# The passage from a chunked delta-rule attention to a mixture of experts, rebuilt, together with the kernel's start and its filler matmuls

## The diff under test

The routing batches in the attention become (0, 7), (7, 9) and (9, 11), each one chunk sooner; for the third only the picks are made there. Its ranks (four tiles) are added at the start of the block behind, and only the last two tiles are routed there. Their rows stand ahead of an expert's other rows, so that the start of each region no longer depends on them. The attention no longer waits for its scatters, the first expert's weights are loaded during chunk 8, their split is cut in four pieces, and the first experts' tile is loaded in the routing block. The cleared tail rows are written in chunks 9 to 11.

At the start 16 identity products run ahead of the first keys, `WARM` goes from 24 to 10, the groups of 8 products become 5, GpSimd's large memsets come after the third normalised key, and half of the first inverse is loaded by ScalarE's queue.

```diff
-    BATCHES = ((0, 7), (7, 9))
+    BATCHES = ((0, 7), (7, 9), (9, 11))
@@ sync, attention
-                if c >= 0:
+                if c == 8:
+                    for dst, src in first_weights:
+                        sp.dma_start(dst, src).then_inc(raw0_loaded, 16)
+                if c >= 9:
@@ gpsimd, attention
-            for i in range(2):
-                nc.gpsimd.memset(inv[i][:, :, :, :], 0.0).then_inc(blocks_zeroed, 1)
...
+            pool.wait_ge(kn_ready, 3)
+            for i in range(2):
+                nc.gpsimd.memset(inv[i][:, :, :, :], 0.0).then_inc(blocks_zeroed, 1)
...
-            for b, (lo, hi) in enumerate(BATCHES):
+            for b, (lo, hi) in enumerate(BATCHES[:2]):
...
-            pool.wait_ge(scattered, 16 * 2 * TA)
@@ scalar, attention
+                if c == -1:
+                    act.wait_ge(inv_out, 16)
+                    inverse_half_in(act, 0, 1)
                 if c >= 0:
                     copy_u(c, x0_mm, u0_ready)
+                b = batch_at(c, 0)
+                if b is not None:
...
+                    nc.scalar.activation(t2, t1, ACT.Exp, scale=-1.0).then_inc(exp_out, 1)
+                    act.wait_ge(exp_out, b + 1)
+                    nc.scalar.activation(t1, t2, ACT.Ln, bias=1.0).then_inc(ln_out, 1)
+                if c >= 0:
                     copy_u(c, x1_mm, u_ready)
@@ tensor, attention
-            FILL, WARM = 4, 24
+            FILL, WARM = 5, 10
             pe.wait_ge(made, 6)
+            fill(16, YB + 1, True)
             for c in range(FIRST, NCH):
...
                 elif c >= 0:
-                    fill(2 * FILL, YB + 1, True)
+                    fill(FILL, YB + 1, True)
+                if batch_at(c, 1) is not None:
+                    batch_ranks(batch_at(c, 1))
...
                 elif c == -1:
-                    fill(2 * FILL, YB + 1, True)
+                    fill(FILL, YB + 1, True)
+                elif there(c + 1):
+                    pe.wait_ge(gx_ready, BP * c)
+                    fill(FILL, GB, True)
@@ mixture, routing block
-    TA = NT - 3 * BP
+    TS, TA = NT - 3 * BP, NT - BP
+    WP = 4
@@ sync
+                sp.wait_ge(table_ready, 1)
+                row = sp.value_load(table[0:1, ROW:ROW + 1], min_val=0, max_val=E * region_rows - TE)
+                sp.wait_ge(scattered, 16 * 2 * NT)
+                sp.dma_start(xin[:, :, :], xs[bass.ds(row, TE), :].rearrange("(r p) d -> p r d", p=P)).then_inc(x_loaded, 16)
@@ gpsimd
+                for b, (lo, hi) in enumerate(((TS, TA), (TA, NT))):
+                    for x in range(2):
+                        pool.wait_ge(xslots_ready, 2 * b + x + 1)
+                        for t in range(lo, hi):
+                            pool.indirect_dma_start(xs, bass.IndirectOffsetOnAxis(ap=rt[f"xslot{x}"][:, t:t + 1], axis=0),
+                                                    xall[:, t * DM:(t + 1) * DM], None).then_inc(scattered, 16)
@@ scalar
+                nc.scalar.activation(warm[:, :], warm[:, :], ACT.Exp)
...
+                split(0, WP // 2)
...
+                split(WP // 2, WP)
@@ vector
+                dve.wait_ge(ranks_done, 1)
+                src, last = ranks(nc, rt, E, TS, TA, bank[3], link)
+                link(last)
+                slots_to_rows(TS, TA, 0)
...
                 magnitude(nc, rt, E, TA, NT).then_inc(exp_in, 1)
+                split(0, 1)
...
+                slots_to_rows(TA, NT, 2)
...
+                V.tensor_copy(table[:, ROW:ROW + MALL], tf[:, 1, :]).then_inc(table_ready, 1)
+                split(1, WP)
```

More of the change, by code:

```diff
@@ L113, in slots_of, with attention @@
     return nc.vector.tensor_copy(dst[:, lo:hi], r["slotf"][:, lo:hi])
-def attention(nc, dims_of, q, k, v, beta, gate, noise, img_k, img_i, xs, ys, xall, ident, rt, region_rows):
+def attention(nc, dims_of, q, k, v, beta, gate, noise, img_k, img_i, xs, ys, xall, ident, rt, region_rows, raw, raw0_loaded, first_weights, scattered):
     B, H, S, D, E = dims_of
@@ L271, in load_q, with inverse_half_in @@
             eng.dma_start(qT[x % 3][:, :, :], q[x]).then_inc(q_in[x % 3], 16)
+        def inverse_half_in(eng, x, half):
+            for blk in range(NBK):
+                at = C * half + BK * blk
+                wide = 2 * BK if blk % 2 == 0 else BK
+                eng.dma_start(inv[x % 2][at:at + BK, :, :, BK * blk:BK * blk + wide].rearrange("t u m s -> t (u m) s"),
+                              bass.AP(img_i.tensor, (2 * blk + half) * U * 4 * BK * BK,
+                                      [[2 * BK, BK], [2 * BK * BK, 2 * U], [1, wide]])).then_inc(inv_in[x % 2], 16)
         STEPS = 2 * BK
@@ L315, in inverse_blocks_in @@
             def inverse_blocks_in(x):
[L316 to L322, removed]
+                for half in range(1 if x == 0 else 2):
+                    inverse_half_in(sp, x, half)
             load_k(sp, 0)
@@ L452, in _ @@
                     squares(c + 4)
+                if c == -1:
+                    act.wait_ge(inv_out, 16)
+                    inverse_half_in(act, 0, 1)
                 if c >= 0:
                     copy_u(c, x0_mm, u0_ready)
+                b = batch_at(c, 0)
+                if b is not None:
+                    lo, hi = (BP * t for t in BATCHES[b])
+                    t1, t2 = rt["t1"][:, lo:hi, :], rt["t2"][:, lo:hi, :]
+                    act.wait_ge(exp_in, b + 1)
+                    nc.scalar.activation(t2, t1, ACT.Exp, scale=-1.0).then_inc(exp_out, 1)
+                    act.wait_ge(exp_out, b + 1)
+                    nc.scalar.activation(t1, t2, ACT.Ln, bias=1.0).then_inc(ln_out, 1)
+                if c >= 0:
                     copy_u(c, x1_mm, u_ready)
@@ L539, in _ @@
             for c in range(FIRST, NCH):
[L540 to L544, removed]
                 if c >= 0:
@@ L563, in _ @@
                             magnitude(nc, rt, E, BP * BATCHES[r][0], BP * BATCHES[r][1]).then_inc(exp_in, 1)
+                    b = batch_at(c, 1)
+                    if b is not None:
+                        lo, hi = (BP * t for t in BATCHES[b])
+                        at = BP * 2 * E
+                        dve.wait_ge(ranks_mm, b + 1)
+                        V.tensor_copy(rt_bank[:, 2 * lo * E:2 * hi * E], banks[GB + 1][:, at:at + 2 * (hi - lo) * E]).then_inc(ranks_ready, 1)
                     dve.wait_ge(x0_mm, BP * c + 2)
@@ L604, in _ @@
                         dve.wait_ge(noise_in, 16)
-                        rt_link(V.tensor_scalar(rt["region"][:, :], rt["iota8"][:, :], float(region_rows), None, ALU.mult))
+                        rt_link(V.tensor_scalar(rt["region"][:, :], rt["iota8"][:, :], float(region_rows), 256.0, ALU.mult, ALU.add))
                         rt_link(V.memset(rt["carry"][:, :], 0.0))
@@ L623, in _, with logits_taken @@
             QUARTERS = [(h, b, a) for pair in (((0, 0), (1, 1)), ((0, 1), (1, 0))) for h in range(H) for b, a in pair]
+            def logits_taken(c):
+                wait(pe, lg_ready, c)
+                wait(pe, ranks_ready, sum(hi + 1 <= c for lo, hi in BATCHES))
             def k_state(c):
@@ L686, in turn_k @@
                 wait(pe, t32_ready, x - 2)
-                wait(pe, ranks_ready, sum(hi + 2 <= x - 3 for lo, hi in BATCHES))
                 for hg in range(HG):
@@ L698, in k_k @@
                 wait(pe, gx_ready, BP * (x - 3))
-                wait(pe, lg_ready, x - 3)
+                logits_taken(x - 3)
                 for h, bp, half in QUARTERS:
@@ L709, in k_q @@
                 wait(pe, gx_ready, BP * (x - 2))
-                wait(pe, lg_ready, x - 2)
+                logits_taken(x - 2)
                 for h, bp, half in QUARTERS:
@@ L728, in merge_left @@
                 pe.wait_ge(g16_ready, x + 1)
-                wait(pe, ranks_ready, sum(hi + 2 <= x - 1 for lo, hi in BATCHES))
                 pe.wait_ge(kT_ready, HG * min(x + 2, NCH - 1) + 2)
@@ L755, in turn_y @@
                 pe.wait_ge(pt_ready, BP * min(m + 3, NCH))
-                wait(pe, lg_ready, m)
+                logits_taken(m)
                 for bp in range(BP):
@@ L778, in batch_ranks @@
                 rhs = rt["both"][:, lo:hi, :].rearrange("p t e -> p (t e)")
-                mm(banks[TB + 1][:, 0:n], rt["before"][:, :], rhs, start=True, stop=True)
-                mm(banks[TB + 1][:, n:2 * n], rt["ones"][:, :], rhs, start=True, stop=True).then_inc(ranks_mm, 1)
+                at = BP * 2 * E
+                mm(banks[GB + 1][:, at:at + n], rt["before"][:, :], rhs, start=True, stop=True)
+                mm(banks[GB + 1][:, at + n:at + 2 * n], rt["ones"][:, :], rhs, start=True, stop=True).then_inc(ranks_mm, 1)
             pe.wait_ge(made, 6)
+            fill(16, YB + 1, True)
             for c in range(FIRST, NCH):
@@ L820, in _, with mixture @@
                 elif c == -1:
-                    fill(2 * FILL, YB + 1, True)
+                    fill(FILL, YB + 1, True)
                 if there(c + 1):
                     couple(c + 1)
```

(117 more changed lines are left out.)

33 lines of the change are left out of this document (12 added, 21 removed).

## The computation

```python
# 1 attention: B=4, H=8, S=768, D=48; state per head is 48x48
k_n = k / (norm(k) + 1e-6)
for t in range(S):
    y[t] = q[t] @ state
    state += beta[t] * outer(k_n[t], v[t] - k_n[t] @ state)
# 2 experts: E=8, F=1024, two experts for each token
logits = x @ w_gate
noisy = logits + log1p(exp(x @ w_noise)) * noise
top2 = two largest of noisy; weights = softmax over those two
out[token] += weight * relu(x @ w1[e]) @ w2[e]      # for both experts
# 3 dense: h = x @ w_in (384 -> 2048)
out = (h * clip(h + 3, 0, 6) / 6) @ w_out
```

## Where the time went without the edit

| what | value |
|---|---|
| median of three timed runs | 1397.73 us (1396.15 to 1407.59) |
| the profiled execution | 1385.98 us, span 1384.2 us |
| busy in the span | PE 91%, DVE 34%, ACT 26%, POOL 31% |
| granted clock, 360 to 390 us | 0.50, PE busy 5.28 of 30 us |
| PE waits, 250 to 430 us: experts' first tile for DMA / first transposes behind the attention / second rank matmuls | 29.2 / 14.3 / 5.5 us |
| PE waits for the picks of the first batch, ahead of `before` matmuls at 279.24 | 2.07 us |
| PE waits at the start, ahead of L691 / L702 | 10.0 / 10.5 us |
| k_k of the first chunk (12.59) / of the second (18.27) | 3.32 / 1.91 us |
| DVE L520 at 7.16, while POOL clears `inv` / at 11.93 | 1.25 / 0.17 us |
| eight identity products at 48.62 / 296.25 | 2.02 / 2.02 us |
| one indirect DMA of POOL, busy / from one to the next | 0.96 / 1.26 us |

### Its profile

How to read it: one execution, slowest core, us unless ns; L and a number is a source line. 1 busy time by engine, 2 the same in 40 slices (tenths; PEclk the granted TensorE clock), 3 DMA queues, 4 the chain that set the end, 5 groups by cost and what they waited for, 6 DMA issues and landing times. The chain is left out here.

```text
span 1384.2 us, 33702 instructions
## 1 busy us (share of the span) xinstructions
PE 1256.6 (91%) x14504; PEld 1195.2 (86%) x14505; DVE 470.2 (34%) x1066; ACT 359.6 (26%) x726; POOL 430.6 (31%) x526
## 2 busy tenths in 40 slices
PE   3998999999409999999899999994999999999998
PEld 3888888889309999999899999993888888898887
DVE  5333423432252222222222222224343434343432
ACT  3122222211122222222222222223233323232322
POOL 3544344336257433324255270705111111110000
PEclk8999999987659999999999999996999999999999
DMA  5465565544362231313131331223011101010000
GB/s 161 100 152 125 130 145 116 125 97 152 137 234 98 102 136 46 136 46 136 45 125 40 130 135 47 96 86 100 26 42 28 42 26 42 26 42 3 20 3 23
DMA packets 124114, 121.26 MB, mean 88 GB/s; under 512 B 81312, under 2 KB 105232, under 8 KB 123632
## 3 DMA queue, kind: packets, MB, share of 16 engines
q1 hardware_dynamic: 107360, 60.40, 16.5%
q0 software_dynamic: 12624, 47.19, 9.9%
q10 hardware_dynamic: 4032, 12.19, 2.8%
HBM read 74.93 MB, written 44.83 MB: 87 GB/s over the span
## 5 line engine op out<-in xcount | busy, mean ns | idle before, releaser
L1191 DVE SCALAR_TENSOR_TENSOR hlo<-mbank,hhi 128x256 fp32r<-128x256 f32 x232 | 98.4, 424 | 354.7 <-ACT hhi L1144 354.7
L1144 ACT ACTIVATE hhi<-mbank 128x256 fp32r<-128x256 f32 x232 | 88.9, 383 | 368.9 <-PE mbank L1230 368.9
L1080 POOL TENSOR_TENSOR whi<-raw,unit 128x6144 fp32r<-128x6144 f32 x8 | 83.4, 10422 | 278.3 <-PE mbank L1243 266.9
L1243 PE MATMUL mbank<-whi,hhi 128*128 128x384 f32 x464 | 162.1, 349 | 0.0
L1243 PE MATMUL mbank<-wlo,hhi 128*128 128x384 f32 x464 | 157.9, 340 | 0.0
L1243 PE MATMUL mbank<-whi,hlo 128*128 128x384 f32 x464 | 157.0, 338 | 0.0
L1425 DVE SCALAR_TENSOR_TENSOR xall<-xall,mbank 128x512 f32<-128x512 f32 x96 | 66.0, 688 | 237.5 <-ACT xall L1361 237.5
L1323 POOL DMA_INDIRECT xall<-expert_out,slots x48 | 48.2, 1004 | 288.5 <-DVE xall L1384 227.5
L1361 ACT ACTIVATE xall<-mbank,three 128x512 f32<-128x512 f32 x96 | 66.1, 689 | 269.2 <-PE mbank L1460 269.2
L1474 PE MATMUL mbank<-whi,ghi 128*128 128x384 f32 x384 | 131.2, 342 | 0.1
L1474 PE MATMUL mbank<-wlo,ghi 128*128 128x384 f32 x384 | 129.8, 338 | 0.0
(11 more groups left out here) (221 smaller groups left out, 2082.9 us busy)
## 6 DMA issues: line engine op xcount, KB each, us to landing
raw<-in_moe_w POOLq DMA_DIRECT2D x14, 1536.0 KB, 9.1
xin<-expert_in SPq DMA_DIRECT2D x30, 384.0 KB, 3.1
expert_out<-yb SPq DMA_DIRECT2D x29, 384.0 KB, 2.5
gram_image<-KK SPq DMA_DIRECT2D x24, 256.0 KB, 3.4
inverse_blocks<-F SPq DMA_DIRECT2D x12, 512.0 KB, 4.1
qT<-in_q ACTq DMA_DIRECT2D x9, 512.0 KB, 6.8
out<-xall SPq DMA_DIRECT2D x48, 96.0 KB, 2.1
vin<-in_v ACTq DMA_DIRECT2D x10, 384.0 KB, 4.7
```

The source lines that it names most:

```text
L1080: nc.gpsimd.tensor_tensor(whi[par][:, :], raw[:, :], unit[:, 0:1].to_broadcast([P, WC]), ALU.mult).then_inc(hi_split, 1)
L1144: nc.scalar.activation(hhi[:, f, :], bank[b][:, 0:TE], ACT.Relu).then_inc(hhi_done[b], 1)
L1191: nc.vector.scalar_tensor_tensor(out=hlo[:, f, :], in0=bank[b][:, 0:TE], scalar=0.0, in1=hhi[:, f, :].bitcast(F32), op0=ALU.max, op1=ALU.s ...
L1243: last = nc.tensor.matmul(bank[6 + r][:, 0:DM], h[:, f, r * P:(r + 1) * P], w[par][:, WH + f * DM:WH + (f + 1) * DM], start=(f == 0 and n ...
```

## Measured

New time over old: 0.9653, so faster.

The changed kernel took 1352.28 us in the median (1350.45 to 1354.03, four runs) against 1399.92 us (1396.15 to 1407.59, four runs): a ratio of 0.9653, interval 0.9607 to 0.9699. That is 47.6 us less. The profiled executions show 35.0 us of it (spans 1349.2 and 1384.2 us), because the one of before, at 1385.98 us, was 12 to 15 us under the medians of its kernel (1397.73, 1399.92 and 1401.01 us in three sets). So differences of stretches are read from the traces here, and differences of whole kernels from the timed runs. Of the nineteen runs of the kernel before in the set that most experiments share, two fell in a slower state (1416.24 and 2096.23 us), and the ratios leave them out.

A forecast was written before the change was run, and what follows sets the result against it. TensorE was taken to set the time nearly everywhere, idling long only at the start and in the passage. Gap 12.5 + routing block 10 + start 7 + late chunks 7 = 36.5 us: 1397.7 becomes about 1361 us, range 1349 to 1373.

The forecast's parts named there:

- The gap behind the attention: Passage: next block starts about 1.2 us behind the last copy, no longer waiting for scatters issued until 364.4 us; 12.5 us less.
- The routing block: Block's start to experts' first transposes: eight scatters start early, four follow late tiles; about 30 us from 40.0, 10 less.
- The start: Up to the first inverse and the products after it: queues, memsets, warm key products and shorter groups save 7 us.
- its largest term: Start: the first inverse's eight loads, issued by one queue from 36.3 us on, go by two queues; 3 us saved.
- The other terms of the start: Start: moved memsets 1 us, warm key products 1.5, two groups of products cut from 8 to 5 another 1.5.
- The warm key products: Start: key products running warm should save 1.5 us.
- the moved memsets: Start: moving the memsets should save 1 us.
- The two shorter groups behind the first inverse: Start: two groups of products cut from 8 to 5 should save 1.5 us.
- The late chunks: Three fewer identity products in six places save some 6 us, chunk 10's new group costs 1, picks' wait goes: 7 us.
- a wait for picks: Late chunks: the 2.07 us wait for the first picks goes.
- The possible gain by the clock: Late chunks: keeping the clock up, where a slow 19 us stretch costs some 9 us, could add to the sum.
- The cost of the early weights: Attention: early weights and routing hold up inverse loads and VectorE; part of the slower side, needing over 37 us (chance 0.01).

## Review

### Why the prediction was right, and which steps missed

The main cause of the 47.6 us is the rebuilt passage from the attention to the experts. In the traces it takes 27 us less, in the changed kernel and in the one that has the passage alone. With it alone, and start and filler as before, the kernel took 1369.2 us against 1397.7: 28.5 us less by the medians, 20 by the ratio (0.9856, interval 0.9759 to 0.9953). The 27 us are in two pieces, the first two of what follows.

- **The gap behind the attention: right, but for the batches more than for the wait.** Forecast: 12.5 us less, because the block's end no longer waits for scatters issued until 364.4 us. TensorE's wait fell from 14.3 to 0.85 us, 13.4 less, in each of the four kernels that have the new passage. With the wait for the scatters taken out of the kernel before and nothing else, it was still 12.6 us and the time did not move (ratio 0.9998, interval 0.9957 to 1.0039): GpSimd had to issue the second batch first. With the ranks one chunk sooner it had finished 10 us ahead of the block's end.
- **The routing block: right in kind, 3.5 us too small.** Forecast: 30 us from its start to the experts' first transposes, from 40.0. It was 26.5 us. The row numbers for the last two tiles' scatters came after 13.3 us (forecast 15) and the last scatter ended after 21.5 us (forecast 22 to 26), and from there to the transposes it took 4.9 us and not 6, since the load is issued inside the block and without a barrier. Most of the gain is that picks made in the attention let the first scatter start after 3.9 us and not 13.9, and the zeros be written after 5.9 us and not 16.0. The forecast counted scatters on GpSimd alone, and they are only one of the two things that set the end. The tile's load waited last for the scatters, but only 1.3 us longer than for the zeros. With VectorE's subtraction moved behind the scatters GpSimd was done 2.8 us sooner and the block took 26.3 us, hardly less: of the 5.5 MB of scatters and zeros, which filled the DMA engines (348 GB/s), the zeros were still under way.
- **The start: 7 us forecast, 5.3 gained in the trace and 2 to 3 in the timed runs; its largest term was misread.** The forecast took 46.6 us for the end of a wait for the inverse's eight loads and gave 3 us to a second queue. TensorE did not wait there. It was busy with 24 identity products from 41.11 to 46.71 us, and the inverse had landed by 45.2 us. The cut to ten products, which the sum did not have, gave 3.1 us: they end at 42.79 us, and the matmuls on the inverse start at 42.72. That this comes near the forecast's 3 us is luck. The second queue only kept the loads out of the way: with one queue they would have landed 7.9 to 8.9 us behind the first issue, at 43.1 to 44.2 us (an estimate from the kernel before), so it was worth 0.4 to 1.4 us. The Trainium skill, DMA: Bandwidth & Descriptors, Rules for kernel authors, says that spreading transfers over issuing engines only saves issue time; this trace agrees, the eight loads being issued in 2.0 in place of 5.6 us and landing after 3.9 us in the median as against 4.0.
- **The other terms of the start.** The warm key products (1.91 in place of 3.32 us) and the moved memsets (VectorE's scaling at 6.99 us took 0.33 in place of 1.25) were put at 2.5 us. They brought the first gram image's write forward by 2.5 us, from 17.04 to 14.56, but VectorE could begin the solve only 1.5 us sooner, 23.37 for 24.88, waiting for the blocks read back, and wrote the inverse out 1.1 us sooner, and TensorE came to its identity products 0.8 us sooner. The two shorter groups behind the first inverse gave 1.3 us (forecast 1.5). In the timed runs the filler of the late chunks alone took 13.6 us off, and start and filler together 16.9 (11.5 and 13.7 by the ratios), which leaves 2 to 3 us for the start, within wide intervals.
- **The late chunks: mis-sized, 7 us forecast.** The sum had the shorter groups of identity products at 5 us net and a wait for picks at 2. That wait, 2.07 us in the kernel before, is gone in the trace. With the groups of five in chunks 9 to 11 alone the kernel took 1387.4 us against 1401.0, 13.6 us less (ratio 0.9918, interval 0.9883 to 0.9953), so the term of 5 us was too small by more than half. Only 2.7 us are fewer products at the full clock. The possible gain by the clock, some 9 us, was named and left out of the sum; it was taken from one slow stretch of 19 us, where the trace of the kernel before has two, 13.5 and 16.9 us, at a granted clock of 0.50 with TensorE busy throughout. From the second product on chunk 9's inverse to the attention's end it took 78.3 to 84.0 us at a granted clock of 0.82 to 0.89 in three executions with groups of eight, and 69.3 to 75.8 us at 0.84 to 0.98 in five with groups of five. As the clocks overlap, it is not proven that the shorter groups cause the higher clock; that the kernel got faster by them is.
- **The cost of the early weights: named as a risk, not in the sum.** With 3 MB moving from 290.7 us on, TensorE stood still for 2.7 and 1.0 us in chunk 9. With the load put back into the routing block these waits fell to one of 0.9 us, the block took 28.5 us, and the kernel 1349.8 us against 1352.3, with runs that overlap: the early load brought nothing.

In all 36.5 us were forecast and 47.6 measured, 3 us inside the end of the range. In the passage, with the wait for picks, 24.5 us were forecast and 29 are seen in the traces; for start and filler 12 were forecast and 16.9 measured. The two measured parts make 45.4 us by the medians and 34 by the ratios, where the whole is 47.6 and 49, so up to 15 us are not accounted for by these runs; the medians of the kernel before alone were 1397.7 to 1401.0 us in three sets.

### What to carry to other kernels

The block behind a barrier starts as late as the slowest engine ahead of it lets it, so look at when that engine gets its last work; taking away a wait behind that work gave 1.7 us of the gap and nothing that the time shows, giving it the work a chunk sooner, with the wait gone too, took 13 us off the gap. Where a stretch is paced by two things, here GpSimd's scatters and the bytes in flight, relieving one shows what the other costs: add up the bytes before counting instructions. Before a start is put down to a load, look whether the engine was idle ahead of it: here it was working off its own filler, and the load had landed. Products that only bridge a wait should be no longer than the wait, and a load moved early belongs where the DMA engines and the engine on the path have room for it.

### What was not expected of the hardware

- One scatter issued by GpSimd took 6.24 us in place of 0.96 beside a VectorE subtraction of 6.54 us with both inputs in SBUF; cut in four, pieces of 1.7 us stretched one scatter to 2.50 and one to 2.19 us, and the second of these ended at 371.62 us while three pieces ran in a row from 369.04 to 374.13. With none beside them, all twelve took 0.96 to 0.98 us. The Trainium skill, SBUF — State Buffer, on SBUF's two separate sides, says that a VectorE operation with two inputs in SBUF can take the port pair it shares with GpSimd for its whole length, against a GpSimd operation that reads SBUF; the rows agree.
- With the DMA engines full (share 1.02, 370 GB/s) TensorE stopped for 2.7 us in the middle of a run of matmuls for which the profile names no wait; with the 3 MB load moved away the stop was 0.9 us. What it waited for is not shown.
- The same attention code ended at 355.3 us in one execution of the kernel before and at 367.7 us in the one without the block's wait. At the second product on chunk 9's inverse they stood at 271.3 and 289.4 us, without any change ahead of it. The granted clock up to there was 0.96 and 0.90: stretches at half clock (0.50, that is 1.2 GHz) come at other places in each execution. A difference of 10 us in one pair of traces of this kernel needs timed runs to be believed.
